# Second layer: the low-weight product of the last 64 rows, done for two f in two halves of the PE rows

**Trace summary.** The page is one execution under the profiler, slowest core; times in us unless marked ns, Lnnn a source line. Parts: engine busy times, 40 slices in busy tenths (PEclk is TensorE's granted clock), DMA queues, the critical chain, the costliest instruction groups (busy, mean ns, idle before and its releaser), DMA issues.

```text
span 1169.8 us, 40193 instructions
## 1 busy us (share of the span) xinstructions
PE 1086.2 (93%) x17452; PEld 903.5 (77%) x17452; DVE 564.2 (48%) x824; ACT 437.3 (37%) x738; POOL 499.6 (43%) x793
## 2 busy tenths in 40 slices
PE   3568778999999999999999999999999999999998
PEld 2456666777777777777777777777899999999997
DVE  7545567667545464546444423233434344444343
ACT  2433444444444443344432222243333333333332
POOL 3468886848466667674938100163110101010000
PEclk9567779999999999999999999999999999999999
DMA  6344426676766667666744554695201010100000
GB/s 97 59 66 75 75 55 196 199 202 168 196 184 164 163 163 185 164 164 173 201 128 140 141 159 130 223 320 172 77 1 50 1 49 0 49 0 22 0 22 22
DMA packets 207009, 136.19 MB, mean 116 GB/s; under 512 B 166017, under 2 KB 184193, under 8 KB 206849
## 3 DMA queue, kind: packets, MB, share of 16 engines
q1 hardware_dynamic: 194592, 126.33, 40.8%
q10 hardware_dynamic: 12256, 7.51, 2.5%
HBM read 107.61 MB, written 21.23 MB: 110 GB/s over the span
## 4 chain that ended last, share of the span: by engine, by line
PE 82%; DVE 5%; issue 4%; ACT 3%; DMA 3%; SPq 1%; POOL 1%; ACTq 0%; DVEq 0%; POOLq 0%
PE ps L457 6%; PE ps L446 6%; PE ps L1283 5%; PE ps L1282 5%; PE ps L1281 5%; PE ps L459 5%; PE ps L458 5%; PE ps L1301 4%; PE ps L1300 4%; PE ps L1302 4%; PE ps L503 3%; PE ps L505 2%; PE ps L504 2%; PE ps L461 2%; PE ps L460 2%
## 5 line engine op out<-in xcount | busy, mean ns | idle before, releaser
L187 POOL TENSOR_TENSOR ws<-ws,tmp 128x30 f32<-128x30 f32 (+4 forms) x330 | 196.5, 595 | 25.8
L184 POOL TENSOR_TENSOR tmp<-ws 128x30 f32<-128x30 f32 (+4 forms) x330 | 180.8, 548 | 23.8
L1118 POOL CAST x_a<-x_in 128x1536 f32 (+1 forms) x6 | 8.8, 1474 | 320.4 <-PE ps L1304 190.6
L457 PE MATMUL ps<-x_a,gv 128*128 128x512 f32 x288 | 125.8, 437 | 13.4 <-DVE pair L887 7.2
L1363 DVE TENSOR_TENSOR g<-pair,ps 128x512 f32<-128x512 f32 x96 | 66.0, 688 | 134.7 <-ACT pair L1342 134.7
L1283 PE MATMUL ps<-wo_hi,gv 128*128 128x320 f32 x384 | 118.7, 309 | 0.0
L1282 PE MATMUL ps<-wo_lo,gv 128*128 128x320 f32 x384 | 118.5, 309 | 0.0
L1281 PE MATMUL ps<-wo_hi,gv 128*128 128x320 f32 x384 | 118.2, 308 | 0.0
L459 PE MATMUL ps<-x_a,gv 128*128 128x512 f32 x288 | 114.0, 396 | 0.0
L458 PE MATMUL ps<-x_l,gv 128*128 128x512 f32 x288 | 113.7, 395 | 0.0
L1342 ACT ACTIVATE pair<-ps 128x512 f32<-128x512 f32 x96 | 57.5, 599 | 147.5 <-PE ps L1304 147.5
(11 more groups left out here) (144 smaller groups left out, 2302.4 us busy)
## 6 DMA issues: line engine op xcount, KB each, us to landing
gv<-gv_t SPq DMA_DIRECT2D x60, 768.0 KB, 5.6
wo<-wo_t SPq DMA_DIRECT2D x60, 320.0 KB, 3.3
gv_t<-gv SPq DMA_DIRECT2D x12, 768.0 KB, 3.7
winv_kb<-winv SPq DMA_DIRECT2D x120, 40.0 KB
nat_w<-w_dram SPq DMA_DIRECT2D x96, 40.0 KB, 2.3
nat_v<-v_dram SPq DMA_DIRECT2D x192, 20.0 KB, 2.0
nat_r<-r_dram SPq DMA_DIRECT2D x192, 20.0 KB, 3.3
wo_t<-wo SPq DMA_DIRECT2D x12, 320.0 KB, 4.5
```

The lines of the kernel that those rows point to most:

```text
L184: engine.tensor_tensor(tmp[:, 0:below, 0:j], ws[:, j + 1:C, j:j + 1].to_broadcast([T, below, j]), ws[:, j:j + 1, 0:j].to_broadcast([T, bel ...
L187: engine.tensor_tensor(ws[:, j + 1:C, 0:j], ws[:, j + 1:C, 0:j], tmp[:, 0:below, 0:j], ALU.add).then_inc(step, 1)
L457: mm(out, hi[:, cols], x_a[:, at0, m], start=m == 0, stop=False)
```

**Old kernel.**

| what | value |
|---|---|
| time, median of 3 executions (lowest to highest) | 1172.04 us (1171.6 to 1174.96) |
| the profiled execution: its time, its span | 1171.51 us, 1169.8 us |
| mean granted clock of PE, whole span | 0.955 of full speed |
| granted clock of PE from 900 to 1140 us (second layer) | 1.00 |
| busy from 900 to 1140 us (240 us): PE, VectorE, ScalarE, GpSimd | 240.00, 97.98, 84.45, 17.13 us |
| matmuls of the change's line (L1304), 512 columns | 96 |

**Computes.**

```python
def _moe2_ref(x, w_in, w_out):                    # x [3072, 320], w_in [320, 2048], w_out [2048, 320]
    h = x @ w_in
    g = h * (1.0 / (1.0 + np.exp(-1.702 * h)))
    return (g @ w_out).astype(np.float32)
```

**Modification.** The second layer goes through f in pairs. For both f of a pair the seven other matmuls are done first; then the `wi_lo` product of the last 64 rows is done for the even f with partitions 0 to 63 and for the odd f with partitions 64 to 127, with the 64 real rows only. For this the high part of x is also needed in the lower partitions: GpSimd copies it there (`x_s`, in the room of the first layer's `x_a`). The 24 matmuls that contract with w_out then follow for both f. PE's hardware loop over the tiles is unrolled, and GpSimd waits for the first layer's `val_done` before it begins on the second.

```diff
@@ gpsimd
+        pool.wait_ge(val_done, FUSED)
         two.gpsimd(pool)
@@ split_x, third()
+        if x_s is not None:
+            engine.tensor_copy(x_s[:, bass.ds(half, 1)], x_in[lower, 2:3])
         engine.tensor_tensor(tile, x_in[lower, 2:3], tile.bitcast(F32), ALU.subtract).then_inc(done, 1)
@@ second
+    x_s = moe["x_a"][P // 2:, 0, 0:2]
@@ second, tensor, tile
-            for f in range(NF):
-                n = t * NF + f
...
-                mm(h, wi_hi[:, 2, cols], xa[2], start=False, stop=False)
-                mm(h, wi_lo[:, 2, cols], xa[2], start=False, stop=True).then_inc(s["in_done"], 1)
-                if f >= LAG:
-                    contract(n - LAG, f - LAG, first, t if f == LAG and not first else None)
...
-        tiles(pe, tile)
+            xs = x_s[:, bass.ds(half, 1)].rearrange("p k c -> p (k c)")
+            low_x = (x_a[0:P // 2, bass.ds(half * KT + 2, 1)].rearrange("p k c -> p (k c)"), xs)
+            for f0 in range(0, NF, 2):
+                for f in (f0, f0 + 1):
...
+                    for k in range(2):
+                        mm(h, wi_hi[:, k, cols], xa[k], start=(k == 0), stop=False)
+                        mm(h, wi_hi[:, k, cols], xl[k], start=False, stop=False)
+                        mm(h, wi_lo[:, k, cols], xa[k], start=False, stop=False)
+                    mm(h, wi_hi[:, 2, cols], xa[2], start=False, stop=False)
+                for i, f in enumerate((f0, f0 + 1)):
+                    rows = slice(i * P // 2, (i + 1) * P // 2)
+                    mm(ps[:, f % HB], wi_lo[rows, 2, f * P:(f + 1) * P], low_x[i], start=False, stop=True).then_inc(s["in_done"], 1)
+                for f in (f0, f0 + 1):
+                    n = t * NF + f
+                    if f >= LAG:
+                        contract(n - LAG, f - LAG, first, t if f == LAG and not first else None)
...
+        for t in range(TILES):
+            tile(t, t == 0)
```

More of the change, by code:

```diff
@@ L1096, in load_x, with split_x @@
         sp.dma_start(x_in[rows, 2], x_t[2 * P:, tok]).then_inc(loaded, 16)
-def split_x(pool, engine, x_in, x_a, x_l, t, loaded, used, x_step, done, waited):
+def split_x(pool, engine, x_in, x_a, x_l, t, loaded, used, x_step, done, waited, x_s=None):
     import concourse.bass as bass
@@ L1253, in split @@
             used = None if isinstance(t, int) else (s["in_done"], (t - 1) * NF)
-            return split_x(pool, nc.gpsimd, x_in, x_a, x_l, t, s["x_loaded"], used, s["x_step"], s["x_split"], s["waited"])
+            return split_x(pool, nc.gpsimd, x_in, x_a, x_l, t, s["x_loaded"], used, s["x_step"], s["x_split"], s["waited"], x_s)
         for step in split(0):
@@ L1313, in tensor @@
-        tiles(pe, tile)
+            for f0 in range(0, NF, 2):
+                for f in (f0, f0 + 1):
+                    n = t * NF + f
+                    cols = slice(f * P, (f + 1) * P)
+                    if first:
+                        pe.wait_ge(s["w_lo_done"], f // FG + 1)
+                    if not first or f >= HB:
+                        pe.wait_ge(s["g_done"], n - HB + 1)
+                    h = ps[:, f % HB]
+                    for k in range(2):
[7 more added lines that the diff above has]
+                for f in (f0, f0 + 1):
+                    n = t * NF + f
+                    if f >= LAG:
+                        contract(n - LAG, f - LAG, first, t if f == LAG and not first else None)
+                    elif not first:
+                        pe.wait_ge(s["w_lo_done"], GROUPS)
+                        ins = contract(n - LAG, NF + f - LAG, False)
+                        if f == LAG - 1:
+                            ins.then_inc(s["acc_done"], 1)
```

**After the run.** About level: a run takes 0.4% more time than it did.

| | before | changed |
|---|---|---|
| median of 6 executions (lowest to highest), us | 1173.03 (1171.6 to 1174.97) | 1178.61 (1177.45 to 1180.76) |
| profiled execution: time, span, us | 1171.51, 1169.8 | 1177.84, 1176.1 |
| granted clock of PE, whole span | 0.955 | 0.967 |
| second layer, first L1300/L1307 to last L1283/L1287 matmul, us | 819.2 to 1163.9 = 344.7 | 818.0 to 1170.2 = 352.2 |

The changed kernel is slower: the ratio of its time to the time before is 1.004, with a 95% interval of 1.0022 to 1.0058. By the traces the second layer grew by 352.2 - 344.7 = 7.5 us. The two profiled executions differ by less, 6.3 us, because the second layer began 1.2 us earlier in that of the changed kernel.

The account below looks back on a forecast made before the run. PE was taken to bound the second layer; 48 pairs losing 0.19 to 0.31 us each, 9 to 15 us in all, with 1172 + 9 at the low end, gave 1181 us, range 1164 to 1187.

Parts of the forecast that it names:

- PE sets the end: Second layer: PE is busy for all of 240 us from 900 to 1140 us, so its savings or losses move the end.
- The two halves overlap: The two 64-row products of a pair run side by side; wholly so at no other cost, 11 us would go.
- the later start of the second half: In each pair, the second 64-row product's offset behind the first, estimated at 0.05 to 0.11 us.
- The change of form: Between 128-row and 64-row matmuls, each pair: 0.87 to 0.99 us replaces 0.68 us, losing 0.19 to 0.31 us.
- the open load on the way back: The first full matmul after the 64-row ones has its weight load not done ahead, costing 0.11 us.
- the first half's own load in the open: The first 64-row product's weight load is not done ahead, costing 0.05 to 0.11 us per pair.
- the forecast's sum: Second layer, 48 pairs: net loss of 9 to 15 us in all.
- What lies off the path: GpSimd's copy, later `in_done` and unrolled loop cost nothing: about 7 us until f's block is contracted, chain needs about 5.
- The way to the other side: Changing between 128x128 and 64x128 costs nothing, both halves overlap, kernel ends at 1162 us; faster was given 0.22.

**Why the prediction was right.**

**The cause.** The kernel got slower because PE must change from matmuls of 128 rows to matmuls of 64 and back in every pair of blocks f, and on each change the next weights are not loaded ahead: the load stands still for 0.35 us on the way in and 0.24 us on the way back. From the last 128-row matmul of 512 columns to the streaming of the first one of 320, a pair now takes 0.86 us where three full steps took 0.68 us. With the low product put back on all 128 rows, and everything else left as changed, the kernel ran at 1.0002 of the time before, and its second layer was 8.4 us shorter than the changed one's. With a change for every f in place of every pair it took 1210.38 us, 0.62 us more per pair in the second layer than in the changed kernel.

The Trainium skill, TensorEngine Tiling (Array Packing), section Key Properties, says that changing the tiling mode drains TensorE. The trace agrees with it: the step into the 64-row form is 0.32 us instead of 0.23, and the weight load stands still for 0.35 us before it. A drain as such has no row in the trace.

**PE sets the end: right.** The forecast put every saving or loss of PE in the second layer straight into the end. PE was busy for all of the 349 us from 820 to 1169 us in the changed kernel too, and the second layer's 7.5 us more, less the 1.2 us by which it began earlier, are the 6.3 us between the two profiled executions; the medians differ by 5.6 us.

**The two halves overlap: right, and better than estimated.** The forecast allowed 0.05 to 0.11 us for the later start of the second half. Here the term was mis-sized. By the starts in the trace the second half begins 2 to 4 ns after the first, and a single half product took 0.42 us to the next load where two took 0.43. Both weight loads of a pair also lie together within 0.19 us. With both products in the same half, so that they could not overlap, the kernel took 1188.88 us, 0.23 us more per pair in the second layer. The Trainium skill, TensorE: Matmul & The Clock Gate, section Part 3: Packing small matmuls — row/col tiling, gives about 4 ns for this offset; the trace agrees, with 3 ns on the mean.

**The change of form costs 0.19 to 0.31 us net per pair: right in kind, a little too much.** The forecast added 0.87 to 0.99 us from rows of the first layer, where whole-array matmuls stand next to small ones with 32 weight columns. That these prices hold with 128 weight columns too was an assumption. The steps that it read there, 0.33 in and 0.11 for the open load on the way back, came back as 0.32 and 0.11. The rest, from the first half to the next load, took 0.43 us, where the forecast had 0.43 to 0.55: the offset is next to nothing, while the first half's own load in the open stands at the upper end of its 0.05 to 0.11 us (with both products in the same half, the first one's step was 0.335 us, 0.11 more than a usual one). So 0.86 - 0.68 = 0.18 us is lost at the change.

**What the forecast did not count.** The pair lost only 7.34 - 7.19 = 0.15 us. The other 0.03 us came back in the second f of the pair: its six steps from one 512-column matmul to the next took 1.36 us, those of the first f 1.39 us, as before the change. The order in pairs alone gives this back: with the low product put back on 128 rows a pair took 7.17 us, and the second layer was 0.9 us shorter than before the change. Together 48 x 0.15 = 7.2 us, against 7.5 us measured in the second layer and 9 to 15 us in the forecast's sum. So the loss lies under the low end of that sum. The forecast of 1181 stood on this low end (1172 + 9), and the median ended at 1178.61 us, 2.4 us under it.

**What lies off the path: right.** The forecast held the copy, the later `in_done` and the unrolled loop to cost nothing, since a block has about 7 us until it is contracted and the chain of ScalarE and VectorE needs about 5. GpSimd's copy took 0.76 us per tile, and PE waited for no other engine in the second layer. In the changed kernel the 64-row products of one pair ended at 906.39 us. VectorE finished the last low part of g for that pair at 911.10 us, 4.7 us later (first line), and the contraction of the pair began 2.6 us after that (second line):

```profile
910.41 0.69 DVE L1363 TENSOR_TENSOR gv<-g,gv 128x512 fp32r<-128x512 f32 x1 [0.69 <-ACT gv L1342]
913.66 0.42 PE L1285 MATMUL ps<-wo_hi,gv 128*128 128x320 f32 x1
```

The kernel with all of these and the old 128-row product ran as the kernel before.

**The way to the other side, a free change of form and 1162 us: it fell.** The change is not free with 128 weight columns either; the halves overlap, but the step of 0.225 us that this saves is less than the about 0.4 us that the two changes cost (0.18 us net loss plus the step saved).

**What to carry to other kernels.**

Packing two 64-row matmuls side by side saves one step, 0.225 us here, but going into the 64-row form and back cost about 0.41 us, nearly two steps of 512 columns. By these two numbers, as an estimate, it would pay from two such pairs (0.45 us saved) between two changes; no run here tried that. So count the changes first, and read their price from a place in the trace where small matmuls stand between full ones: here the gap in the weight loads showed it, with 32 weight columns as with 128.

**What the hardware showed beyond that.**

In these traces the steps of 512 columns are a little shorter where VectorE and ScalarE rest. In the changed kernel, the busy time of the engines over the six steps of the first f and then of the second f (columns: stretch, its length, busy us and count of PE, PEld, VectorE, ScalarE, GpSimd, granted clock, DMA share, GB/s):

```profile
902.60:903.99 1.39, 1.39 (x9) 1.13 (x8) 0.69 (x1) 0.43 (x1) 0.00 (x0) 1.00 0.00 0
904.21:905.57 1.36, 1.36 (x7) 1.13 (x6) 0.00 (x0) 0.00 (x0) 0.00 (x0) 1.00 0.00 0
909.94:911.33 1.39, 1.39 (x9) 1.13 (x8) 0.69 (x1) 0.43 (x1) 0.00 (x0) 1.00 0.00 0
911.55:912.91 1.36, 1.36 (x7) 1.13 (x6) 0.00 (x0) 0.00 (x0) 0.00 (x0) 1.00 0.00 0
```

Both stretches have the same matmuls at the same clock, and no transfer ran. The kernel before has 1.39 us in both f of such a stretch, with VectorE busy for 0.69 and ScalarE for 0.42 us in each:

```profile
901.85:903.24 1.39, 1.39 (x9) 1.13 (x8) 0.69 (x1) 0.42 (x1) 0.00 (x0) 1.00 0.00 0
905.44:906.83 1.39, 1.39 (x9) 1.13 (x7) 0.69 (x1) 0.42 (x1) 0.00 (x0) 1.00 0.00 0
```

Whether the other engines' work is the reason was not tried; the two only go together in these rows. The quicker f also differs in its place: it follows matmuls of 512 columns, and the slower ones follow matmuls of 320.
